# 624 rows instead of 640 for each expert of a two-stage mixture-of-experts kernel, and one block of bookkeeping on VectorE moved

**Trace summary.** How to read it: one execution, slowest core, us unless ns; L and a number is a source line. 1 busy time by engine, 2 the same in 40 slices (tenths; PEclk the granted TensorE clock), 3 DMA queues, 4 the chain that set the end, 5 groups by cost and what they waited for, 6 DMA issues and landing times. The chain is left out here.

```text
span 1012.3 us, 18602 instructions
## 1 busy us (share of the span) xinstructions
PE 992.4 (98%) x7173; PEld 903.5 (89%) x7173; DVE 436.7 (43%) x1188; ACT 368.2 (36%) x906; POOL 340.5 (34%) x317
## 2 busy tenths in 40 slices
PE   8999999999999999999999999999999999999994
PEld 7999898989989898999999898899998989898983
DVE  4664343442535345353355534443534434444410
ACT  5553343334324342432344423433434233343410
POOL 2780022121211212110112424563828373745211
PEclk9999999999999999999999999999999999999998
DMA  6655244242423324230234242772626465564312
GB/s 231 198 184 124 84 153 109 73 131 85 137 96 125 104 77 133 84 115 26 102 105 136 44 135 45 179 171 71 160 73 151 95 156 109 137 134 109 58 18 36
DMA packets 83098, 113.79 MB, mean 112 GB/s; under 512 B 19264, under 2 KB 45888, under 8 KB 83008
## 3 DMA queue, kind: packets, MB, share of 16 engines
q1 hardware_dynamic: 69104, 84.74, 27.8%
q0 software_dynamic: 13472, 27.31, 13.3%
q10 hardware_dynamic: 432, 0.52, 0.2%
HBM read 83.52 MB, written 29.02 MB: 111 GB/s over the span
## 5 line engine op out<-in xcount | busy, mean ns | idle before, releaser
L885 PEld LDWEIGHTS bank<-xr,wr 128*128 128x128 f32 x2592 | 325.0, 191 | 9.6 <-issue 0.8
L885 PE MATMUL bank<-xr,wr 128*128 128x256 f32 x2592 | 327.7, 283 | 0.4 <-issue 0.4
L986 PE MATMUL bank<-wr 128*128 128x256 f32 (+1 forms) x1536 | 229.3, 309 | 0.7 <-DVE xr L1554 0.4
L986 PEld LDWEIGHTS bank<-wr 128*128 128x128 f32 x1536 | 226.7, 190 | 2.2 <-DVE xr L1554 0.8
L707 POOL DMA_INDIRECT arena<-x_rows,shared x120 | 132.1, 1101 | 145.1 <-DVE v_nat L1542 96.8
L902 PE MATMUL bank<-wr,hr 128*128 128x512 f32 x648 | 174.9, 405 | 0.0
L1170 ACT ACTIVATE arena<-bank 128x256 f32<-128x256 f32 x108 | 41.4, 384 | 265.9 <-PE bank L885 257.0
L902 PEld LDWEIGHTS bank<-wr,hr 128*128 128x128 f32 x648 | 113.8, 188 | 26.9 <-issue 5.8
L1430 DVE SCALAR_TENSOR_TENSOR arena<-arena,bank 128x256 f32<-128x256 f32 x108 | 45.4, 420 | 211.6 <-ACT arena L1170 189.8
L1001 PE MATMUL bank<-wr 128*128 128x512 f32 x576 | 132.8, 390 | 0.0
L1001 PEld LDWEIGHTS bank<-wr 128*128 128x128 f32 x576 | 107.5, 188 | 21.9
(11 more groups left out here) (140 smaller groups left out, 739.9 us busy)
## 6 DMA issues: line engine op xcount, KB each, us to landing
arena<-moe_w SPq DMA_DIRECT2D x40, 512.0 KB
arena<-moe_w SPq DMA_DIRECT2D x96, 128.0 KB
p_rows<-arena SPq DMA_DIRECT2D x28, 256.0 KB, 2.1
v_nat<-p_rows SPq DMA_DIRECT2D x112, 64.0 KB
arena<-gv SPq DMA_DIRECT2D x12, 512.0 KB, 4.0
out<-zeros POOLq DMA_DIRECT2D x20, 256.0 KB, 3.2
x_rows<-arena SPq DMA_DIRECT2D x9, 512.0 KB, 4.3
arena<-v SPq DMA_DIRECT2D x34, 128.0 KB, 3.2
```

The source lines that it names most:

```text
L885: mm = pe.matmul(o, gv_w[:, f, w, kk], xr[:, g % 2, x, kk], start=(m + kk + n == 0), stop=(kk == KC - 1 and n == 2), skip_group_check=True)
L986: mm = pe.matmul(ps_h[u % 2][:, 0:n], w1_r[e % 2][:, a, kk, f * P:(f + 1) * P], xT[p][:, b, kk], start=(kk + x == 0), stop=(kk == KC - 1 a ...
```

**Starting point.**

| | before |
|---|---|
| median of 3 runs | 1014.07 us (1013.69 to 1014.99) |
| profiled execution | 1014.13 us, span 1012.3 us, granted clock 0.993 |
| PE matmul | 992.4 us, 98% of the span |
| PE weight load | 903.5 us, 89% |
| DVE | 436.7 us, 43% |
| ACT | 368.2 us, 36% |
| POOL | 340.5 us, 34% |

**Computes.**

```python
def _moe_ref(x, w_gate, w_val, w_out):
    gate = 1.0 / (1.0 + np.exp(-(x @ w_gate)))
    return (gate * (x @ w_val)) @ w_out

def _moe2_ref(x, w_gate, w_noise, noise, w1, w2):   # x 2304 x 512, w1 8 x 512 x 1024
    noisy_logits = x @ w_gate + np.log1p(np.exp(x @ w_noise)) * noise
    top2 = np.argpartition(-noisy_logits, 2, axis=1)[:, :2]
    top2_l = np.take_along_axis(noisy_logits, top2, axis=1)
    top2_l = top2_l - top2_l.max(-1, keepdims=True)
    top2_w = np.exp(top2_l)
    top2_w /= top2_w.sum(-1, keepdims=True) + 1e-09
    for e in range(8):
        for k in range(2):
            mask = top2[:, k] == e
            h = np.maximum(x[mask] @ w1[e], 0.0)
            out[mask] += top2_w[mask, k, None] * (h @ w2[e])
```

**Modification.** An expert's head part holds 368 rows instead of 384: the third tile has 112 rows. The upward matmuls of the head part stream 368 columns; the downward matmuls of the third tile load 112 columns of weights and still stream 512. ReLU, the low part of the hidden values, the scaling and the scatter of that tile shrink likewise; the gather and the transposition of its rows stay at 128. Since 16 slots of the third tile are unused, the slot of a row that stands at or behind 368 in its expert is raised by 16, by two new VectorE instructions for each of the nine groups. The counting of left-over tiles on VectorE stands behind `xt_low(8)` and `xt_low(9)` instead of before them. The table has room for 20 tiles of an expert instead of 19, and an expert overflows into a left-over tile from row 625 on instead of 641.

```diff
--- before.py
+++ after.py
@@ -62,9 +62,13 @@
     HEAD, LATE = 3, 2
     TILES = HEAD + LATE
     HT, LT = HEAD * P, LATE * P
+
+
+    SHORT = 16
+    HR = HT - SHORT
     EARLY = GROUPS - 2
     AHEAD = 2
-    PER = TT
+    PER = TT + 1
 
 
     SQUARES = AHEAD * TILES
@@ -80,7 +84,7 @@
     UW = 2 * EXW // UNITS
     assert NE == 8 and EXW == F2C * DM and DM == 512 and F2 == 1024 and UW == F2
 
-    assert (CH * TOK + AHEAD * HT - 2 * TILES * P) // P < MORE
+    assert (CH * TOK + AHEAD * HT - 2 * (HR + LT) + 2 * P) // P < MORE and TOK + SHORT <= PER * P
     assert (HD, WIN, GP, KC, FC) == (64, 64, 4, 4, 12) and TOK == NB * WIN and NB == 4 * GROUPS == B * BLOCKS
     assert NW == FC * DM
 
@@ -145,6 +149,8 @@
         top = sb("top", [P, 4, 2])
         base_i = sb("base_i", [P, NE], I32)
         run = sb("run", [P, NE])
+
+        third = sb("third", [P, NE])
         slot_f = sb("slot_f", [P, CH, 2])
         slot_t = sb("slot_t", [P, 3, CH, 2], I32)
         slot_i = sb("slot_i", [P, TT, CH], I32)
@@ -376,6 +382,10 @@
         def row_weight(m):
             e, a = divmod(m, TILES)
             return tab_first_w[:, e, a, 1:2] if is_early(m) else tab_w[:, e * PER + a, 1:2]
+
+        def rows_in(a):
+
+            return P - SHORT if a == HEAD - 1 else P
 
         def part(a):
 
@@ -657,7 +667,7 @@
                 pool.iota(base_i[:], pattern=[[PER * P, NE]], base=0, channel_multiplier=0).then_inc(consts2, 1)
                 pool.iota(slot_t[:].rearrange("p a b c -> p (a b c)")[:, 0:NE], pattern=[[-1, NE]], base=NE,
                           channel_multiplier=0).then_inc(consts2, 1)
-                pool.iota(steps_i[:], pattern=[[P, PER - TILES]], base=TILES * P, channel_multiplier=0).then_inc(consts2, 1)
+                pool.iota(steps_i[:], pattern=[[P, PER - TILES]], base=HR + LT, channel_multiplier=0).then_inc(consts2, 1)
                 pool.iota(quarter[:], pattern=[[0, 1]], base=0, channel_multiplier=1).then_inc(consts2, 1)
                 pool.iota(more_i[:, 0], pattern=[[1, MORE]], base=0, channel_multiplier=0).then_inc(consts2, 1)
                 pool.memset(below8[:].rearrange("p a b -> p (a b)"), 1.0).then_inc(consts2, 1)
@@ -722,7 +732,8 @@
                         pool.wait_ge(scattered[u], 16 * scatters(m, u))
                 pool.wait_ge(ys_done, m + 1)
                 pool.nop(nofuse=True)
-                pool.indirect_dma_start(out[:, :], bass.IndirectOffsetOnAxis(row_no(m), 0), y_s[:, m % 2], None,
+                n = rows_in(a)
+                pool.indirect_dma_start(out[:, :], bass.IndirectOffsetOnAxis(row_no(m)[0:n], 0), y_s[0:n, m % 2], None,
                                         compute_op=ALU.add).then_inc(scattered[m % 2], 16)
 
             split_out(0)
@@ -980,16 +991,17 @@
                     pe.wait_ge(ht_lo, u - 1)
                 else:
                     pe.wait_ge(h_done, LAST - 1 + u)
-                n = HT if p == 0 else LT
+                n = HR if p == 0 else LT
                 for kk in range(KC):
                     for x, (a, b) in enumerate(((0, 0), (0, 1), (1, 0))):
-                        mm = pe.matmul(ps_h[u % 2][:, 0:n], w1_r[e % 2][:, a, kk, f * P:(f + 1) * P], xT[p][:, b, kk],
+                        mm = pe.matmul(ps_h[u % 2][:, 0:n], w1_r[e % 2][:, a, kk, f * P:(f + 1) * P], xT[p][:, b, kk, 0:n],
                                        start=(kk + x == 0), stop=(kk == KC - 1 and x == 2))
                 mm.then_inc(up_done, 1)
 
             def down(e, a):
                 m = TILES * e + a
                 p, cols = part(a)
+                n = rows_in(a)
                 pe.wait_ge(e_lo, UNITS * (e + 1))
                 if m >= 2:
                     pe.wait_ge(ys_done, m - 1)
@@ -998,7 +1010,7 @@
                 for f in range(F2C):
                     pe.wait_ge(ht_lo, F2C * half_no(e, p) + f + 1)
                     for x, (i, j) in enumerate(((0, 0), (0, 1), (1, 0))):
-                        mm = pe.matmul(ps_e[m % 2], hT[p][:, i, f, cols], w2_r[:, j, f], start=(f + x == 0),
+                        mm = pe.matmul(ps_e[m % 2][0:n], hT[p][:, i, f, cols.start:cols.start + n], w2_r[:, j, f], start=(f + x == 0),
                                        stop=(f == F2C - 1 and x == 2))
                 mm.then_inc(down_done, 1)
 
@@ -1242,7 +1254,8 @@
                     act.wait_ge(down_done, TILES * (e - 1) + (HEAD if p == 0 else TILES))
                 else:
                     act.wait_ge(hr_used, LAST)
-                act.activation(hT[p][:, 0, f], ps_h[u % 2][:, 0:HT if p == 0 else LT], ACT.Relu).then_inc(ht_hi, 1)
+                n = HR if p == 0 else LT
+                act.activation(hT[p][:, 0, f, 0:n], ps_h[u % 2][:, 0:n], ACT.Relu).then_inc(ht_hi, 1)
 
             def rows_out(e, a):
                 m = TILES * e + a
@@ -1251,7 +1264,8 @@
                     act.wait_ge(scattered[m % 2], 16 * (m // 2))
                 if m == HEAD:
                     act.wait_ge(tab_in, 16)
-                act.activation(y_s[:, m % 2], ps_e[m % 2], ACT.Copy, scale=row_weight(m)).then_inc(ys_done, 1)
+                n = rows_in(a)
+                act.activation(y_s[0:n, m % 2], ps_e[m % 2][0:n], ACT.Copy, scale=row_weight(m)[0:n]).then_inc(ys_done, 1)
 
             exps(0)
             exps(1)
@@ -1498,12 +1512,16 @@
             def slots(g):
 
                 dve.wait_ge(ranked, g + 1)
+                if g == 0:
+                    link(dve.tensor_scalar(third[:], run[:], float(HR), None, ALU.add))
                 link(dve.tensor_tensor(t_b[:], ps_rank[:, 0:2], over(run[:], TE, 1), ALU.add))
                 dve.tensor_tensor(run[:], run[:], ps_rank[:, 2], ALU.add).then_inc(rank_read, 1)
                 dve.wait_ge(rank_read, g + 1)
                 if g == EARLY - 1:
                     for e in range(AHEAD):
-                        link(dve.tensor_scalar(run[:, e:e + 1], run[:, e:e + 1], float(e * PER * P + HT), None, ALU.max))
+                        link(dve.tensor_scalar(run[:, e:e + 1], run[:, e:e + 1], float(e * PER * P + HR), None, ALU.max))
+                link(dve.tensor_tensor(t_a[:], t_b[:], over(third[:], TE, 1), ALU.is_ge))
+                link(dve.scalar_tensor_tensor(out=t_b[:], in0=t_a[:], scalar=float(SHORT), in1=t_b[:], op0=ALU.mult, op1=ALU.add))
                 link(dve.tensor_tensor(t_m[:], t_b[:].unsqueeze(1).broadcast_to([P, CH, 2, NE]), marks[:], ALU.mult))
                 link(dve.tensor_reduce(slot_f[:], t_m[:], AX.X, ALU.add))
                 link(dve.tensor_copy(slot_t[:, 0], slot_f[:]))
@@ -1551,8 +1569,9 @@
             def hidden_low(e, p, f):
                 u = F2C * half_no(e, p) + f
                 dve.wait_ge(ht_hi, u + 1)
-                dve.scalar_tensor_tensor(out=hT[p][:, 1, f], in0=ps_h[u % 2][:, 0:HT if p == 0 else LT], scalar=0.0,
-                                         in1=hT[p][:, 0, f].bitcast(F32), op0=ALU.max, op1=ALU.subtract).then_inc(ht_lo, 1)
+                n = HR if p == 0 else LT
+                dve.scalar_tensor_tensor(out=hT[p][:, 1, f, 0:n], in0=ps_h[u % 2][:, 0:n], scalar=0.0,
+                                         in1=hT[p][:, 0, f, 0:n].bitcast(F32), op0=ALU.max, op1=ALU.subtract).then_inc(ht_lo, 1)
 
             mask_max(0)
             mask_max(1)
@@ -1654,6 +1673,9 @@
             dve.scalar_tensor_tensor(out=q_rows, in0=q_rows, scalar=4.0, in1=quarter[:].broadcast_to([P, 4 * (NE - AHEAD) * TILES]),
                                      op0=ALU.mult, op1=ALU.add).then_inc(quarters_done, 1)
 
+            xt_low(8)
+            xt_low(9)
+
 
             rem, before, upto, share = (left[:, i] for i in range(4))
             link(dve.tensor_copy(steps, steps_i[:]))
@@ -1676,8 +1698,6 @@
             link(dve.tensor_copy(left_f[:, 2], upto[:, NE - 1:NE].broadcast_to([P, MORE])))
             dve.tensor_copy(more_i[:], left_f).then_inc(left_done, 1)
 
-            xt_low(8)
-            xt_low(9)
             for f in range(F2C):
                 hidden_low(1, 1, f)
                 if f < KC:
```

**Outcome.** Faster: a run takes 0.62% less time than it did.

The changed kernel takes 1007.88 us (median of 6 runs, 1006.3 to 1008.6) against 1013.91 us (1013.69 to 1014.99) for the kernel before: a ratio of 0.9938 with a 95% interval of 0.9926 to 0.9949. It is faster by about 6.0 us.

A forecast was written before the change was run, and what follows sets the result against it. TensorE was taken to bound the kernel where the change acts; 5.0 us from the head part's columns and 1.12 us from the closed gap, together 6.1 us, gave 1007.9 us, range 1006.8 to 1013.0.

The forecast's parts named there:

- The columns: Head part's upward matmuls: 16 columns fewer save 6.5 ns in each of 768 matmuls, 5.0 us in all.
- The gap: PE's second transposition of gathered rows: its 1.12 us wait closes with the left-over count behind both low parts.
- What was said to stay hidden: Two small DVE instructions for each group, and smaller ReLU, scaling and scatter: no effect on the time.
- The load that could not be read: Third tile's 112-column weight load: might show 21 to 33 ns more for each of 192 matmuls, ending at 1012 to 1014 us.
- fully exposed: Third tile's weight load exposed like the router's: about 100 ns more, 192 times, ending near 1026 us.
- The strongest way to slower: An expert over 624 rows, about 8 of 100 draws: left-over tile loading weights anew adds some 35 us, to 1043 us.

The follow-up runs named there:

- the kernel with the rows alone: The changed kernel with the count of left-over tiles back ahead of the two low parts: 1010.27 us, ratio 0.9956 to the kernel before.

**Why the prediction was right.**

The forecast was 1007.9 us, and 1007.88 us was measured; an agreement this close is luck, since single runs of the changed kernel lie between 1006.3 and 1008.6 us. The main cause is the one that the forecast named: TensorE has no slack in the expert part, so 16 columns less in each of 768 matmuls shorten the run. With 384 columns streamed again and all else of the change kept, the kernel took 1013.99 us, and its expert part (in the trace, from the first expert matmul to the start of the last expert's two late tiles) was 5.31 us longer. With the rows changed and the count left where it was it took 1010.27 us against 1014.64 us for the kernel before on the same chip.

**The columns.** The forecast took 6.5 ns a matmul from the mean durations of 384 and 256 columns, 5.0 us in all. In the trace one expert's upward part fell from 28.17 to 27.51 us, 6.9 ns a matmul, 5.3 us for eight experts. The distance between starts gives the size more truly than the durations, which overlap.

**The gap.** The forecast was that PE's wait of 1.12 us closes once the count of left-over tiles stands behind the two low parts, and that the count's 5 us of VectorE work then fall beside busy matmuls. With this move alone the kernel took 1013.17 us, 1.5 us less than the 1014.64 us of the kernel before, and the expert part was 1.54 us shorter. The 0.4 us more are mainly a second wait, of 0.37 us among the first late matmuls of expert 1, that the forecast had left out. That wait was also gone with the rows changed and the count where it was, so on top of the rows the move gave 1.26 us; why the rows close it was not looked into.

**What was said to stay hidden.** The forecast let the two new slot instructions vanish behind PE. In eight of nine groups they did. In group 7 they stand on VectorE ahead of a low part for which PE's next transposition waits, and the gated part (from the first gated matmul to the first expert matmul) became 0.29 us longer, in every kernel that had them in that place. With the low part moved ahead of them, in the kernel with 610 rows for an expert, the 0.3 us were gone again (522.74 instead of 523.04 us). With the comparison done nine times instead of once in each group, the kernel took 1012.80 us, about 3.9 us more: this slack is short.

**The load that could not be read.** The forecast named as its open term a load of 112 columns that might cost 21 to 33 ns more each, 4 to 6 us, and fully exposed 100 ns more each (that is 19 us, which would end near 1027 us and not at the forecast's 1026). It costs 2 ns: with the narrow load and 384 columns streamed the expert part was 0.44 us longer than with the move alone, for 192 loads, and with all five tiles loading 112 columns 1.76 us longer, for 912. The record of the load itself gets shorter: 188 ns for 128 columns, 174 for 112, 134 for 64. The Trainium skill, page "TensorE: Matmul & The Clock Gate", section "LDWEIGHTS (loading the stationary operand)", gives columns / 1.2 ns for a load; the trace agrees with the slope, (188 - 134) / 64 = 0.84 ns a column, while the durations hold some 80 ns beside it. The Trainium skill, same page, section "Weight-path perf modes — Fast Weight Load (FWL) and DoubleRow", says that the compiler switches a fast weight load on only with 128 weights and a type other than FP32. By that rule, and if these float32r weights do not count as FP32, the 112-column loads could have become slower. The trace doesn't bear that out: 188, 174, 163, 161 and 134 ns for 128, 112, 98, 96 and 64 columns fall evenly, so the 128-column load shows no faster mode that a narrower one would lose. The matmuls behind the narrow loads became 2 ns slower (392 instead of 390 ns); why was not shown.

**The sum.** Three steps lead from the kernel before to the changed one, each read between two kernels: 1.54 us less for the move; 0.44 us more in the expert part and 0.29 us more in the gated part with the narrow load and the slot instructions; 5.31 us less for the columns. That is 6.12 us, and the medians differ by 6.0. In the forecast's terms, 5.0 us for the columns were too small by 0.3 and 1.1 us for the gap by 0.4, while the load and the slot instructions, both put at nothing in the 6.1 us, cost 0.7. The errors cancelled.

**The strongest way to slower.** The forecast gave it to an expert with more than 624 rows and priced the left-over tile at some 35 us. The fullest expert has 609 rows, so it did not happen. Provoked with 608 rows for an expert, one row in the left-over tile made the kernel 1048.97 us, and the tile cost 44 us against the kernel with 610 rows: PE idles 13.7 us for the gathered rows, and the 96 upward matmuls then run at a granted clock of 0.50 for 20.7 us. The estimate had not weighed that clock.

**What to carry to other kernels.**

Where TensorE is busy nearly all the time, trim what it streams: the price of a column is read from the distance between starts at two sizes, and padding of a fixed tile is the first place to look, as long as the fullest case still fits, since one row over the edge cost 44 us here. An engine that is busy for 43% of the span (VectorE here) still holds TensorE up where one of its results stands behind unrelated work in its order; moving such a block behind the result that is waited for cost nothing and gave 1.5 us. To measure effects of 0.3 us, cut the traces at the same instruction in each kernel rather than compare medians.

**What the runs showed of the hardware that was not expected.**

- Upward matmuls of 352 columns took longer than those of 354: 26.98 against 26.87 us for one expert's 192 upward matmuls, of which 96 have that width, and 323 against 322 ns for one. The time is not strictly in step with the columns. Why was not tried.
- PE can work at the slow pace while the record shows a clock of 1.00. Between 8 and 12 us ten matmuls of 128 columns took 1.38 us at a recorded clock of 1.00 in the changed kernel and 2.50 us at a recorded 1.00 in the kernel with the rows alone, as long as where the record shows 0.55 and 0.60 (2.50 us, 610 rows). The start-up was 20.3, 22.8 and 21.8 us in these three. So a pace read from durations should stand beside the clock.
- A matmul of 128 streamed columns took some 215 ns at a granted clock of 0.50 (96 in 20.7 us in the left-over tile, with PE busy and the clock at 0.50 in each stretch from 1005 to 1026 us), nearly as long as one of 512 columns at full clock (10.88 us for 48, 227 ns each).
